# Refining a triangular inverse: one step of third order in place of two of second order, inside a fused recurrence and expert kernel

## What was changed

X0 now comes from one bfloat16 round (`x0`), the final transpose times the identity, so it is exactly the bfloat16 transpose read back, copied to float32. The remainder R is formed once in float32, and VectorE evicts it twice: rounded to bfloat16 (`t_b`) and in float32 (`rf`). GpSimd subtracts the two to get the low half `rl_b`. A new round gives the transpose of Y = X0 R (`yt`), which ScalarE copies to bfloat16. The correction `c` adds X0 R_hi, X0 R_lo and Y R_hi in three rounds. The last level no longer updates X, only its transpose. `rf`, `rl_b` and `yt_b` reuse the memory of `xf`, `x_b` and `n_b`.

```diff
-NN = 2
-NX = 1 + NL + NN
+NX = NL + 2
+        rf, rl_b, yt_b = xf, x_b, n_b
-        for k in range(NN):
-            PREP += [("r", k), ("c", k)]
+        PREP = PREP + [("x0", 0), ("r", 0), ("yt", 0), ("c", 0)]
 # GpSimd
+                if kind == "r":
+                    pool.wait_ge(rf_ok, g + 1)
+                    pool.tensor_tensor(rl_b[:, :, :], rf[:, :, :], t_b[:, :, :], ALU.subtract).then_inc(rl_ok, 1)
 # TensorE
                 if kind == "g":
                     pe.wait_ge(e_t, NL * g + k + 1)
                     pe.wait_ge(e_xt, NL * g + k)
-                    tiles(P_X, xt_b, t_b, start="none").then_inc(p_x, 1)
+                    if k < NL - 1:
+                        tiles(P_X, xt_b, t_b, start="none").then_inc(p_x, 1)
                     tiles(P_XT, t_b, xt_b, start="none").then_inc(p_xt, 1)
+                if kind == "x0":
+                    pe.wait_ge(e_xt, NL * (g + 1))
+                    tiles(P_X, xt_b, eyes(eye_b), start="first").then_inc(p_x, 1)
                 if kind == "r":
                     pe.wait_ge(a_ok, g + 1)
-                    pe.wait_ge(e_x, NX * g + 1 + NL + k)
+                    pe.wait_ge(e_x, NX * g + NL + 1)
                     tiles(P_T, nf, xf).then_inc(p_r, 1)
+                if kind == "yt":
+                    pe.wait_ge(e_r, g + 1)
+                    tiles(P_XT, t_b, xt_b).then_inc(p_yt, 1)
                 if kind == "c":
-                    pe.wait_ge(e_r, NN * g + k + 1)
-                    pe.wait_ge(e_xt, NL * (g + 1))
-                    tiles(P_X, xt_b, t_b, start="none").then_inc(p_x, 1)
+                    pe.wait_ge(rl_ok, g + 1)
+                    pe.wait_ge(e_yt, g + 1)
+                    tiles(P_X, xt_b, t_b, start="none")
+                    tiles(P_X, xt_b, rl_b, start="none")
+                    tiles(P_X, yt_b, t_b, start="none").then_inc(p_x, 1)
 # ScalarE
+                if kind == "yt":
+                    act.wait_ge(p_yt, g + 1)
+                    copy(yt_b[:, :, :], pt(P_XT)).then_inc(e_yt, 1)
-                if kind == "c":
-                    act.wait_ge(p_x, NX * g + 2 + NL + x)
+                if kind in ("x0", "c"):
+                    act.wait_ge(p_x, NX * g + NL + (1 if kind == "x0" else 2))
                     copy(xf[:, :, :], pt(P_X)).then_inc(e_x, 1)
 # VectorE
                 if kind == "r":
-                    dve.wait_ge(p_r, NN * g + x + 1)
+                    dve.wait_ge(p_r, g + 1)
                     nc.vector.scalar_tensor_tensor(t_b[:, :, :], pt(P_T), -1.0, wide(eye), ALU.mult, ALU.add).then_inc(e_r, 1)
+                    nc.vector.scalar_tensor_tensor(rf[:, :, :], pt(P_T), -1.0, wide(eye), ALU.mult, ALU.add).then_inc(rf_ok, 1)
```

More of the change, by code:

```diff
@@ L133, in recurrence_and_experts @@
         p_t, e_t, p_x, e_x, p_xt, e_xt, p_r, e_r = (sem(n) for n in ("p_t", "e_t", "p_x", "e_x", "p_xt", "e_xt", "p_r", "e_r"))
+        rf_ok, rl_ok, p_yt, e_yt = (sem(n) for n in ("rf_ok", "rl_ok", "p_yt", "e_yt"))
         p_ak, e_ak, p_rv, e_rv, p_bt, e_bt, p_kt, e_kt = (sem(n) for n in ("p_ak", "e_ak", "p_rv", "e_rv", "p_bt", "e_bt", "p_kt", "e_kt"))
@@ L498, in prepare @@
                     pe.wait_ge(scaled, 2 * g + 1)
-                    pe.wait_ge(e_r, NN * g)
+                    pe.wait_ge(rf_ok, g)
                     for pp, h in STRAIGHT:
@@ L505, in prepare @@
                     pe.wait_ge(e_x, NX * g)
-                    pe.wait_ge(e_xt, NL * g)
+                    pe.wait_ge(e_yt, g)
                     tiles(P_X, xt_b, eyes(eye_b), start="first").then_inc(p_x, 1)
@@ L631, in run @@
                     pe.wait_ge(s_const, NC_FIRST)
-                if kind in ("n", "seed", "t", "g", "r", "c", "ak", "rv", "bt", "kt", "s0"):
+                if kind in ("n", "seed", "t", "g", "x0", "r", "yt", "c", "ak", "rv", "bt", "kt", "s0"):
                     prepare(kind, g, x)
@@ L655, in run @@
                 if kind == "g":
-                    act.wait_ge(p_x, NX * g + 2 + x)
-                    copy((x_b if x < NL - 1 else xf)[:, :, :], pt(P_X)).then_inc(e_x, 1)
+                    if x < NL - 1:
+                        act.wait_ge(p_x, NX * g + 2 + x)
+                        copy(x_b[:, :, :], pt(P_X)).then_inc(e_x, 1)
                     act.wait_ge(p_xt, NL * g + x + 1)
                     copy(xt_b[:, :, :], pt(P_XT)).then_inc(e_xt, 1)
-                if kind == "c":
-                    act.wait_ge(p_x, NX * g + 2 + NL + x)
+                if kind == "yt":
[3 more added lines that the diff above has]
+                    act.wait_ge(p_x, NX * g + NL + (1 if kind == "x0" else 2))
                     copy(xf[:, :, :], pt(P_X)).then_inc(e_x, 1)
```

## The program it belongs to

```python
batch, n_heads, seq, head_dim = (4, 8, 768, 40)
for t in range(S):
    y[:, :, t] = np.einsum('bhd,bhde->bhe', rt, state)
    Sa = np.einsum('bhde,bhe->bhd', state, at)
    state = state * wt[:, :, None, :] - np.einsum('bhd,bhe->bhde', Sa, bt) + np.einsum('bhd,bhe->bhde', vt, kt)
x = y.transpose(0, 2, 1, 3).reshape(B * S, H * D)          # 3072 x 320
h = np.maximum(np.maximum(x @ w1, x @ w2), x @ w3)         # d_ff 768
x = h @ w_out
h = x @ w_in                                               # d_ff 2048
out = (h * np.tanh(softplus(h))) @ w_out2
```

## Where the time went without the edit

| | value |
|---|---|
| time, median of 3 | 1229.24 us |
| profiled execution, own time | 1232.17 us |
| profiled execution, span | 1230.1 us |
| TensorE busy | 1161.3 us, 94% |
| TensorE weight loads busy | 1075.9 us, 87% |
| VectorE / ScalarE / GpSimd busy | 45% / 46% / 37% |
| mean granted TensorE clock | 0.992 of full speed |
| chain that ended last | TensorE 87%, VectorE 6%, ScalarE 3%, GpSimd 2% |
| ScalarE copy of 128x512 into `xf`, mean | 597 ns |
| VectorE masked eviction of 128x512 into `t_b`, mean | 688 ns |
| all TensorE waits on wl of GpSimd | 9.5 us, 12 times |

### Its profile

One profiled execution on the slowest core, in us unless ns is written; L12 is line 12 of the kernel. 1 busy time (PEld: TensorE's weight loads), 2 busy tenths in 40 slices (PEclk: granted clock), 3 DMA queues, 4 the chain that ended last, 5 costly groups with the idle time before them and its releaser, 6 DMA issues.

```text
span 1230.1 us, 49348 instructions
## 1 busy us (share of the span) xinstructions
PE 1161.3 (94%) x22128; PEld 1075.9 (87%) x22128; DVE 550.8 (45%) x962; ACT 563.1 (46%) x1348; POOL 460.6 (37%) x535
## 2 busy tenths in 40 slices
PE   4767999999999999999999999999999999999998
PEld 3667889989988989988989999999998898999887
DVE  5655534634634544543543463463453453442120
ACT  2653365355346345435436426535534534543415
POOL 6661154045036126215216305404603612611607
PEclk9988999999999999999999999999999999999999
DMA  6543132133122223222222213213213222311202
GB/s 200 160 115 95 46 99 83 44 99 96 45 83 69 69 80 86 71 78 72 86 67 78 84 34 109 85 45 97 84 50 89 67 73 75 92 28 31 81 17 65
DMA packets 99712, 96.08 MB, mean 78 GB/s; under 512 B 50992, under 2 KB 82480, under 8 KB 99248
## 3 DMA queue, kind: packets, MB, share of 16 engines
q1 hardware_dynamic: 99504, 92.94, 26.4%
HBM read 85.03 MB, written 3.93 MB: 72 GB/s over the span
## 4 chain that ended last, share of the span: by engine, by line
PE 87%; DVE 6%; ACT 3%; issue 2%; POOL 2%; DMA 0%; POOLq 0%; ACTq 0%; DVEq 0%
PE bank L584 33%; PE bank L461 20%; PE bank L625 12%; PE bank L607 8%; PE bank L478 3%; PE bank L485 3%; PE bank L501 2%; PE bank L530 2%; PE bank L491 2%; DVE t_b L793 2%; PE bank L558 1%; POOL wl L448 1%; DVE t_b L785 1%; POOL gl L442 1%; DVE ak L773 1%
## 5 line engine op out<-in xcount | busy, mean ns | idle before, releaser
L442 POOL TENSOR_TENSOR gl<-room,gh 128x256 fp32r<-128x256 f32 x192 | 148.8, 777 | 257.7 <-ACT room L722 257.0
L793 DVE TENSOR_TENSOR t_b<-bank,level 128x512 bf16<-128x512 f32 x120 | 82.5, 688 | 259.4 <-PE bank L461 259.4
L448 POOL TENSOR_TENSOR wl<-room,wh 128x320 fp32r<-128x320 f32 x192 | 169.5, 883 | 29.8 <-ACT wh L646 27.9
L646 ACT ACTIVATE x_b<-bank 128x512 bf16<-128x512 f32 x120 | 71.2, 593 | 151.8 <-PE bank L461 151.2
L430 POOL TENSOR_TENSOR nf<-nf,eye 128x512 f32<-128x512 f32 x24 | 30.8, 1284 | 272.4 <-ACT n_b L646 272.3
L625 PE MATMUL bank<-wh,gh 128*128 128x320 f32 x384 | 120.7, 314 | 9.8 <-POOL wl L448 9.5
L584 PE MATMUL bank<-x_hi,w_hi 128*128 128x256 f32 x648 | 119.7, 293 | 6.1 <-issue 5.1
L584 PE MATMUL bank<-x_hi,w_in_hi 128*128 128x256 f32 x576 | 117.7, 312 | 4.8 <-ACT room L722 3.9
L625 PE MATMUL bank<-wh,gl 128*128 128x320 f32 x384 | 118.3, 308 | 0.0
L625 PE MATMUL bank<-wl,gh 128*128 128x320 f32 x384 | 118.2, 308 | 0.0
L646 ACT ACTIVATE wh<-room 128x320 fp32r<-128x320 f32 x192 | 90.1, 470 | 58.2 <-PE bank L625 45.2
(11 more groups left out here) (113 smaller groups left out, 2455.6 us busy)
## 6 DMA issues: line engine op xcount, KB each, us to landing
room<-wo SPq DMA_DIRECT2D x192, 160.0 KB, 2.3
st<-bk SPq DMA_DIRECT2D x24, 512.0 KB, 4.0
dec<-wdec SPq DMA_DIRECT2D x24, 260.0 KB, 3.1
ak<-a_in SPq DMA_DIRECT2D x48, 128.0 KB, 4.0
r<-rv_in SPq DMA_DIRECT2D x24, 256.0 KB, 3.1
v<-rv_in SPq DMA_DIRECT2D x24, 256.0 KB, 2.9
tv<-vt_in SPq DMA_DIRECT2D x48, 80.0 KB, 2.7
vu<-vt_in SPq DMA_DIRECT2D x48, 80.0 KB, 2.7
```

The lines of the kernel that those rows point to most:

```text
L442: pool.tensor_tensor(gl[:, n % M2 % GT, :], gr[:, n % GR, :], gh[:, n % M2 % GT, :], ALU.subtract).then_inc(gl_ok, 1)
L448: pool.tensor_tensor(wl[:, n % WS, :], wr[:, n % WR, :], wh[:, n % WS, :], ALU.subtract).then_inc(wl_ok, 1)
L646: return nc.scalar.activation(o, i, ACT.Copy, scale=scale)
L793: nc.vector.tensor_tensor(t_b[:, :, :], pt(P_T), wide(level_mask[x]), ALU.mult).then_inc(e_t, 1)
```

## Forecast, written ahead of the run

TensorE, busy 94% of the span, was taken to bound the kernel: 10.3 us saved over 24 groups, less about 2 us of idle, gives -8 us, to 1221 us; predicted 1221.5 us, range 1216 to 1229.

## On the chip

The kernel needs nearly the same time, 0.27% less.

After the change the kernel takes 1226.96 us (median of 15 runs) against 1230.35 us for the kernel before in the same comparison: 3.4 us less, a ratio of 0.9973 with a 95% interval of 0.996 to 0.9985. One of the 15 executions, of 1775.41 us at a granted clock of 0.562, was in the slow state and is left out of the ratio. The profiled execution took 1226.72 us itself, with a span of 1224.8 us; that of before was 1232.17 us and 1230.1 us. The two traces are thus 5.3 us apart, about 2 us more than the medians, since the profiled execution of before lies above its median.

A forecast was written before the change was run, and what follows sets the result against it.

The forecast's parts named there:

- the half per cent that had been given 0.31: Whole kernel: time within 0.5% of before, chance 0.31; faster by over 0.5% had 0.62, slower by over 0.5% 0.07.
- one saving, 0.43 us for a group: TensorE, each of 24 groups: one float32 round fewer, 19 bfloat16 rounds become 21; 0.43 us saved each, 10.3 us in all.
- The expected idle behind the copy of X0: TensorE in odd groups: r waits for the float32 copy of X0 over the rv round; 0.1 to 0.2 us, about 2 us together.
- GpSimd never holds TensorE up: GpSimd's added pass, about 1.28 us per group, pushes gl back 1.3 us, but 2.72 us of idle there avoids a TensorE stall.
- its strongest way to end slower: Down matmuls in odd groups wait for wl and gl behind blocked GpSimd: 12 x 2.0 = 24 us, giving 1245 us.

## Looking back

### Why the prediction missed

The forecast was 8 us less, to 1221.5 us in a range of 1216 to 1229. Measured were 3.4 us less, 1226.96 us against 1230.35 us: the direction was right, the range held the time, and the gain was less than half of the forecast, inside the half per cent that had been given 0.31.

**The main cause: the first three groups lose 5.2 us, which the sum counted as a gain.** The prediction multiplied one saving, 0.43 us for a group, by all 24 groups. It holds only where expert matmuls stand between the steps of the refinement and hide its passes on the other engines. In the first three groups there are none, and TensorE waits between the steps. The first pass of the fourth group (VectorE's, which writes nf) starts at 104.70 us after the change against 99.53 us before. With the old refinement in the first three groups alone it starts at 99.05 us, and the kernel takes 1223.06 us against 1231.02 us, 8.0 us less. So the start is where about half of the gain of the other 21 groups is given back. In the traces that loss shows as more time at 1.2 GHz, and not as more idle time: from the first to the fourth group's nf pass TensorE was idle for 27.8 us before and 27.6 us after, but busy for 58.6 us before and 64.2 us after, though the new refinement takes it less time at full speed.

**The saving in a steady group: right in kind, too small.** The prediction took 0.93 us for a float32 round, 0.25 us for each of two bfloat16 rounds, and had 0.43 us per group, less some idle time. From the fourth to the last group's nf pass the trace shows 983.80 us before and 973.76 us after, 0.50 us per group, 10.0 us over these 20 groups. Of them 9.75 us are TensorE's busy time, so the premise that its own work counts there is borne out. Why it is 0.50 and not 0.43 us stays open: the rounds' own distances after the change, 0.93 to 0.99 us and 0.28 us, would give 0.37 to 0.43 us.

**The expected idle behind the copy of X0 didn't come.** Put at 0.1 to 0.2 us in each odd group, 2 us together. In the odd group that was read, the copy ends at 677.01 us and the float32 round that reads it starts at 677.16 us, 0.99 us after rv, where two such rounds stood 0.93 us apart before: 0.06 us. In every group from the fourth on the distance is 0.96 or 0.99 us.

**GpSimd never holds TensorE up: true with experts beside it, false without.** In the steady group its new pass, which makes the low half of the remainder, ran from 680.13 to 681.67 us in idle time, as forecast to within 1 us, though it takes 1.52 us and not 1.28. In the second group of all, GpSimd was cutting weights (2.41 us from 62.33 us), the pass came late, and TensorE waited 2.14 us for it, and 0.74 us in the first group. The prediction had named a blocked GpSimd as its strongest way to end slower, but placed it in the odd groups with expert work, 24 us in all; nothing of it came there, as TensorE's waits for wl were 8.6 us over the whole execution after and 9.5 us before. It came in the start, which was never looked at. With the subtraction on VectorE (714 ns instead of 1521 ns, and no queue of cuts ahead of it) the wait is 0.45 us, the fourth group starts at 101.08 us, and the kernel takes 1224.31 us, 6.7 us less than before. That gives back 3.6 of the 5.2 us in the traces; by the times it is less certain, as the interval of this ratio, 0.9941 to 0.9971, overlaps with that of the change, 0.996 to 0.9985.

**The clock was left out.** The prediction priced every round at 2.4 GHz. The mean granted clock from 10 to 100 us was 0.96 before and 0.88 after, TensorE left its slow beginning at 29.9 us before and at 34.4 us after, and right behind the wait of 2.14 us a float32 round took 1.95 us instead of 1.12 us, and bfloat16 rounds 0.43 us instead of 0.28 us. With matmuls put into the gaps of the start, without and with the change, the clock from 13 to 100 us was 1.00 and 0.98, the fourth group started at 99.14 and 99.43 us, and the two kernels took 1230.55 and 1221.51 us: 9.0 us apart instead of 3.4. The Trainium skill, page "TensorE: Matmul & The Clock Gate", Part 1, says that the throttled state is the default and that activity releases it; the trace agrees, with bfloat16 rounds 0.45 us apart near 17 us in the kernel before, and 0.27 us apart at the same place with the fill.

Four pairs of traces say how far the clock accounts for the late start. The stretch is the one from the first to the fourth group's nf pass; the time at half speed is counted by the distance of the rounds before the first rise of the clock and by the granted clock after it. The first pair has 5.37 us where the start of the fourth group has 5.17, as the first group's pass starts 0.20 us earlier after the change.

| pair | at half speed | stretch longer by | TensorE busy | TensorE idle |
|---|---|---|---|---|
| before, after the change | 23.6, 45.4 us | 5.37 us | 58.59, 64.16 us | 27.82, 27.62 us |
| before, after with the subtraction on VectorE | 23.6, 34.2 us | 1.68 us | 58.59, 61.27 us | 27.82, 26.82 us |
| with matmuls in the gaps, without and with the change | 1.5, 5.6 us | 0.20 us | 79.50, 79.60 us | 6.62, 6.72 us |
| with two matmuls after every step, without and with the change | 0.2, 10.0 us | 2.22 us | 83.03, 85.95 us | 7.59, 6.89 us |

The loss is the greater the more time at half speed is added, roughly, and in no pair is TensorE idle for more than 0.1 us longer. A longer chain that simply made TensorE wait would show as idle time. The split isn't exact, as a slow round also covers a wait that would show at full speed, the matmuls put in hide waits too, and each row comes from one execution of each kernel.

What stays open is what brings the clock down. The waits for GpSimd seem to be part of it: after the change the granted clock falls at 65.2 us, within the wait of 2.14 us that ends at 66.35 us, and with the subtraction on VectorE the time at half speed is 34.2 us and not 45.4. But there the clock falls too, at 64.2 us, behind a wait of only 0.45 us, and a float32 round takes 1.98 us, while the kernel before keeps the full clock at that place. And the clock's first rise, in the first group, came at 33.5 us there, at 34.4 us after the change, and at 29.9 and 29.4 us in the two kernels with the old refinement in that group.

### What to carry to other kernels

Multiply a saving only over the stretches whose limit it was read from: here 0.50 us in each of 21 groups bound by TensorE, and a loss of 5.2 us in the three that fill the pipeline, where TensorE waits between the steps and runs at half speed for longer. A change that trades work of the busiest engine for a longer chain over the others can be taken where that chain is hidden and left out where it isn't; the mixed kernel did that and took 1223.06 us. And look at what a queue that is worked off in order holds at the start, when it also prepares constants and weights, before a pass on the path is given to it. A wait there can cost more than its length: in the traces, moving one pass away from GpSimd took 0.8 us off TensorE's idle time and 3.6 us off the start.

### What the runs showed that was not expected

- TensorE's first work runs at half speed in both kernels: bfloat16 rounds start 0.45 us apart at 17 us and still at 26 us, while the windows of 10 to 40 us give a granted clock of 1.00. The distance of the rounds, not that column, shows the clock before its first change. By the rounds, it rises at 29.9 us before the change and at 34.4 us after it.
- Matmuls added to the start were free: 0.8 us of fill at each free place raised TensorE's busy time from 10 to 100 us from 60.54 to 82.53 us, and the kernel took 1230.55 us against 1231.02 us. The finer fill at every step was not free: 1234.77 us against 1228.93 us.
- VectorE's and GpSimd's pass over the same operands took 714 ns and 1521 ns in the mean, on 128x512. In the second group VectorE's took 1.21 us.
